# Values loaded a batch per transfer into the slots of two experts' second weights, which are then loaded behind the loop

**Trace summary.** The page is one execution under the profiler, slowest core; times in us unless marked ns, Lnnn a source line. Parts: engine busy times, 40 slices in busy tenths (PEclk is TensorE's granted clock), DMA queues, the critical chain, the costliest instruction groups (busy, mean ns, idle before and its releaser), DMA issues.

```text
span 453.3 us, 9787 instructions
## 1 busy us (share of the span) xinstructions
PE 423.7 (93%) x3594; PEld 368.0 (81%) x3594; DVE 325.3 (72%) x581; ACT 217.9 (48%) x439; POOL 85.9 (19%) x82
## 2 busy tenths in 40 slices
PE   1999999999999997898699999999999999999995
PEld 1788778878887883253489999999999999999995
DVE  4488887778878875425898777777787777778772
ACT  4356456555665622113654454454454455445441
POOL 4443544455455400000230000000000000000000
PEclk9999999999999998999799999999999999999999
DMA  8588999999999965995000020010001001001001
GB/s 167 108 224 208 259 229 239 249 247 255 228 265 221 231 225 195 372 372 177 1 0 1 0 71 0 2 69 0 0 16 53 0 0 69 0 0 71 0 1 69
DMA packets 122329, 55.49 MB, mean 122 GB/s; under 512 B 104384, under 2 KB 117696, under 8 KB 122304
## 3 DMA queue, kind: packets, MB, share of 16 engines
q1 hardware_dynamic: 122304, 55.15, 45.2%
HBM read 50.38 MB, written 4.72 MB: 122 GB/s over the span
## 4 chain that ended last, share of the span: by engine, by line
PE 87%; DVE 7%; ACT 2%; issue 2%; DMA 1%; POOL 0%; DVEq 0%; POOLq 0%
PE bank L1079 15%; PE bank L1080 15%; PE bank L1081 14%; PE pair_bank L889 9%; PE bank L912 4%; PE bank L901 4%; PE bank L865 3%; PE bank L926 3%; PE bank L1058 2%; PE bank L860 2%; PE bank L1007 2%; PE pair_bank L1058 2%; DVE k_nat L601 2%; PE bank L922 2%; DVE q_nat L600 2%
## 5 line engine op out<-in xcount | busy, mean ns | idle before, releaser
L1079 PE MATMUL bank<-w_hi,g_hi 128*128 128x384 f32 x384 | 130.4, 340 | 3.7 <-DVE g_lo L817 3.7
L1080 PE MATMUL bank<-w_lo,g_hi 128*128 128x384 f32 x384 | 129.9, 338 | 0.0
L1081 PE MATMUL bank<-w_hi,g_lo 128*128 128x384 f32 x384 | 129.1, 336 | 0.0
L807 DVE TENSOR_SCALAR g_e<-g_e 128x512 f32<-128x512 f32 x96 | 46.9, 488 | 44.6 <-ACT g_e L540 44.5
L1079 PEld LDWEIGHTS bank<-w_hi,g_hi 128*128 128x128 f32 x384 | 72.7, 189 | 5.8 <-issue 3.3
L1080 PEld LDWEIGHTS bank<-w_lo,g_hi 128*128 128x128 f32 x384 | 72.8, 189 | 3.8
L1081 PEld LDWEIGHTS bank<-w_hi,g_lo 128*128 128x128 f32 x384 | 72.8, 190 | 0.0
L817 DVE TENSOR_TENSOR g_lo<-g_sb,g_hi 128x512 fp32r<-128x512 f32 x96 | 65.5, 683 | 0.1
L544 ACT ACTIVATE g_hi<-g_sb 128x512 fp32r<-128x512 f32 x96 | 60.0, 625 | 4.6 <-DVE g_sb L812 4.6
L540 ACT ACTIVATE g_e<-bank 128x512 f32<-128x512 f32 x48 | 28.6, 598 | 54.9 <-PE bank L1058 54.9
L540 ACT ACTIVATE g_e<-pair_bank 128x512 f32<-128x512 f32 x48 | 28.7, 597 | 48.0 <-PE pair_bank L1058 48.0
(11 more groups left out here) (128 smaller groups left out, 539.6 us busy)
## 6 DMA issues: line engine op xcount, KB each, us to landing
w_sb<-in_moe_w_dram SPq DMA_DIRECT2D x24, 512.0 KB, 4.8
w_sb<-in_moe_w_dram SPq DMA_DIRECT2D x16, 384.0 KB, 5.6
w_sb<-in_moe_w_dram SPq DMA_DIRECT2D x4, 1536.0 KB, 9.5
f_ring<-in_f_logit_dram SPq DMA_DIRECT2D x24, 192.0 KB, 4.9
q_ring<-in_q_dram SPq DMA_DIRECT2D x24, 192.0 KB, 3.2
k_ring<-in_k_dram SPq DMA_DIRECT2D x24, 192.0 KB, 3.8
v_ring<-in_v_dram SPq DMA_DIRECT2D x24, 192.0 KB, 4.0
out_dram<-o_sb SPq DMA_DIRECT2D x6, 768.0 KB, 3.5
```

The costliest lines, as they stand in the source:

```text
L807: dve.tensor_scalar(g_e[r][:], g_e[r][:], -1.0, 0.0, ALU.add, ALU.min).then_inc(low_done, 1)
L1079: pe.matmul(o, hi, w_hi[:, fc, :], start=fc == 0, stop=False)
L1080: pe.matmul(o, hi, w_lo[fc // (FC2 // 2)][:, fc % (FC2 // 2), :], start=False, stop=False)
L1081: last = pe.matmul(o, lo, w_hi[:, fc, :], start=False, stop=fc == FC2 - 1)
```

**Starting point.**

| what | us |
|---|---|
| time, median of 2 runs | 455.35 |
| span of the profiled execution | 453.3 |
| TensorE busy, whole span | 423.7 (93%) |
| TensorE busy in 20 to 50 us | 29.88 of 30 |
| TensorE busy in 50 to 100 us | 47.82 of 50 |
| TensorE busy in 100 to 150 us | 49.31 of 50 |
| TensorE busy in 210 to 220 us | 6.51 of 10 |
| DMA share in 50 to 100 / 100 to 150 us | 0.99 / 1.00 |
| first matmul of the loop's first chunk (L889) | at 14.18 |
| last layer's first matmul on w_out (L1079) | at 222.05 |

**Reference program.**

```python
# q, k, v, f_logit: (4, 8, 768, 48); x: (3072, 384)
f = 1 / (1 + exp(-f_logit))
for t in range(S):
    state = f[:, :, t, :, None] * state + einsum('bhd,bhe->bhde', k_t, v_t)
    y[:, :, t] = einsum('bhd,bhde->bhe', q_t, state)
x = y.transpose(0, 2, 1, 3).reshape(3072, 384)
logits = x @ phi                              # phi: (384, 32)
slot_input = softmax_over_tokens(logits).T @ x        # 8 experts x 4 slots
for e in range(8):                            # w1: (8, 384, 1024), w2: (8, 1024, 384)
    slot_out[e] = relu(slot_input[e] @ w1[e]) @ w2[e]
x = softmax_over_slots(logits) @ slot_out
out = elu(x @ w_in) @ w_out                   # w_in: (384, 2048), w_out: (2048, 384)
```

**Patch.** The values of a whole batch come in one transfer of 6,144 pieces of 192 bytes, each in a slot of 256 bytes, into one of two buffers. These buffers lie where the second weights of experts 0 and 1 lay, so these two are now loaded behind the loop, ahead of those of experts 2 and 3. Batches 0 and 1 are loaded before the loop, ahead of f of chunk 2 and of phi; batch b + 2 is loaded when the last chunk of batch b has made its output. The loop over batches is written out on all engines, where three of the four ran in a hardware loop before.

```diff
...
     TOK = 512
     TT = TOK // P
     NG = B * S // TOK
-    RING = {"f": 3, "q": 2, "k": 2, "v": 3}
+    RING = {"f": 3, "q": 2, "k": 2}
+    VW = PAIR
     DEEP = 4
     AHEAD = 4
     EGN = P // (B * H)
...
     w_in_rows = w_in.rearrange("(c p) f -> p c f", p=P)
     w_out_rows = w_out.rearrange("(a c p) d -> a p c d", p=P, a=4)
     heads = {n: t.rearrange("b h (c p) d -> b c p h d", p=P) for n, t in
-             (("f", f_logit), ("q", q), ("k", k), ("v", v))}
+             (("f", f_logit), ("q", q), ("k", k))}
+    v_rows = v.rearrange("b h (c p) d -> b p (h c) d", p=P)
 
     ctx = ExitStack()
     with ctx:
...
         w2_sb = [place("w2_sb0", [P, FC1, DM])]
         w_g_at = region(0)
         w2_sb += [place("w2_sb1", [P, FC1, DM])]
+        v_all = [place(f"v_all{i}", [P, H * C, VW], at=[w_g_at + (i - 1) * 4 * FC1 * DM]) for i in range(2)]
         att_at = region(0)
 
         x_sb = place("x_sb", [P, N, DM], at=[x_at])
         w1_sb = place("w1_sb", [P, E * KC, F1], at=[w1a_at])
 
         at = [att_at]
-        ring = {n: [place(f"{n}_ring{i}", [P, H, D], at=at) for i in range(RING[n])] for n in "fqkv"}
+        ring = {n: [place(f"{n}_ring{i}", [P, H, D], at=at) for i in range(RING[n])] for n in "fqk"}
 
         p_lo = [place(f"p_lo{i}", [P, DM], F32R, at=[att_at + i * DM * 4]) for i in range(RING["f"])]
         fall = place("fall", [P, H, D], at=at)
...
 
         f_in = [sem(f"f_in{i}") for i in range(RING["f"])]
         qk_in = [sem(f"qk_in{i}") for i in range(RING["q"])]
-        v_in = [sem(f"v_in{i}") for i in range(RING["v"])]
+        v_in = [sem(f"v_in{i}") for i in range(2)]
         phi_in, w1_in, w_in_in = sem("phi_in"), sem("w1_in"), sem("w_in_in")
         w2_in = [sem(f"w2_in{e}") for e in range(E - 2)]
         w2_late = [sem(f"w2_late{i}") for i in range(4)]
...
 
         def batches(eng, body):
 
-            with eng.Fori(0, B - 1) as b:
-                body(b, False)
-            body(B - 1, True)
+            for b in range(B):
+                body(b, b == B - 1)
 
         def groups(eng, body):
 
...
             def load(names, b, c):
                 for name in names:
                     slot = c % RING[name]
-                    loaded = {"f": f_in, "q": qk_in, "k": qk_in, "v": v_in}[name][slot]
+                    loaded = {"f": f_in, "q": qk_in, "k": qk_in}[name][slot]
                     src = heads[name][bass.ds(b, 1), c].rearrange("a p h d -> (a p) h d")
                     sp.dma_start(ring[name][slot][:], src).then_inc(loaded, 16)
 
+            def load_v(b):
+                sp.dma_start(v_all[b % 2][:, :, 0:D], v_rows[b]).then_inc(v_in[b % 2], 16)
+
             load("fqk", 0, 0)
             load("fqk", 0, 1)
-            load("vf", 0, 2)
-            load("v", 0, 0)
-            load("v", 0, 1)
+            load_v(0)
+            load("f", 0, 2)
+            load_v(1)
             sp.wait_ge(zero_ok, 8)
             for par in range(2):
                 sp.dma_start(phi_sb[PAIR * par:PAIR * par + D, :, :],
...
                     if not (last and c + 3 >= C):
                         sp.wait_ge(k_scaled, n + 2)
                         load("qk", b + (c + 3) // C, (c + 3) % C)
-                        sp.wait_ge(y_done, n + 1)
-                        load("v", b + (c + 3) // C, (c + 3) % C)
                     sp.dma_start(w1_sb[:, bass.ds(n, 1), :].rearrange("p a f -> p (a f)"),
                                  w1_rows[bass.ds(n, 1)].rearrange("a p f -> p (a f)")).then_inc(w1_in, 16)
                     if c < KC:
                         cols = bass.ds(b * (F2 // B), F2 // B)
                         sp.dma_start(w_in_sb[:, c, cols], w_in_rows[:, c, cols]).then_inc(w_in_in, 16)
-                    elif c < KC + 2:
-                        e, rows = c - KC, bass.ds(b * (FC1 // B), FC1 // B)
-                        sp.dma_start(w2_sb[e][:, rows, :], w2_rows[e][:, rows, :]).then_inc(w2_in[e], 16)
+                    if c == C - 1 and b + 2 < B:
+                        sp.wait_ge(y_done, n + 1)
+                        load_v(b + 2)
             batches(sp, body)
 
             def general(_):
...
             flag = read_flag(sp)
             sp.wait_ge(lg_kept, N)
             if_unsafe(sp, flag, general)
-            for e in (2, 3):
+            for e in range(4):
                 sp.dma_start(w2_sb[e][:], w2_rows[e]).then_inc(w2_in[e], 16)
             sp.wait_ge(parts_done, 1)
             for e in (4, 5):
...
                 for c in range(C):
                     n = b * C + c
                     more = not (last_batch and c == C - 1)
-                    values = ring["v"][c % 3]
+                    values = v_all[b % 2][:, :, 0:D].rearrange("p (h c) d -> p c h d", c=C)[:, c]
                     pe.wait_ge(q_ready, n + 1)
                     pe.wait_ge(k_ready, n + 1)
                     for par in range(2):
...
                         for h in range(H):
                             pe.matmul(head(ps_y, h), head(state, h), head(q_t, h), start=h < 2, stop=False,
                                       skip_group_check=True)
-                    pe.wait_ge(v_in[c % 3], 16 * (b * (C // 3) + c // 3 + 1))
-                    tick(pe)
+                    if c == 0:
+                        pe.wait_ge(v_in[b % 2], 16 * (b // 2 + 1))
+                        tick(pe)
                     if c < C - 1:
                         for h in range(H):
                             last = pe.matmul(head(ps_u, h), k_nat[c % 2][:, h, 0:D], values[:, h, :],
...
             turn_c(1)
             pe.wait_ge(hid_t_kept, 2)
             for e in range(4):
-                pe.wait_ge(w2_in[e], 16 if e >= 2 else 16 * B)
+                pe.wait_ge(w2_in[e], 16)
             second_layer(0)
             turn_hidden(1)
             turn_so(0)
```

**After the run.** The kernel now needs 6.5% more time.

The kernel takes 484.78 us after the change (two runs, 483.98 and 485.59) against 455.35 before: a ratio of 1.0653, 95% interval 1.0608 to 1.0698. It is slower by 29.4 us. The profiled execution spans 483.9 us against 453.3.

The account below looks back on a forecast made before the run. The prediction took TensorE to pace the attention loop and DMA to bound the stretch behind it. From 455.4 us it took 4 off and added 6.5 (start), 2 (decay rows) and 6.5 (behind the loop): 466 us, range 457 to 475.

Parts of the forecast that it names:

- the start: Before the loop: nine more old-size value transfers delay phi by about 9 us, TensorE's wait absorbs part; 6 to 7 us longer.
- the stretch behind the loop: Behind the loop: 3.1 MB of weights land later data by 8.4 us, moving so_t's producer chain by about 6.5 us.
- the loop's stalls: In the loop: the later batch loads stand in front of decay rows twice, about 1 us each, 2 us in all.
- The loop's gain: In the attention loop: TensorE sets the pace, so only its idle time can return; 4 us taken off.
- the other side named in the prediction: Start and loop: the start's burst hides entirely, the freed loop returns 8.4 us, cancelling the tail's delay; 454 us.

**Why the prediction was wrong.**

The direction, slower, was right, the amount was not: 466 us were forecast, with 475 as the upper end, and 484.78 measured. The forecast's largest terms were the start and the stretch behind the loop, 6.5 us each; the largest measured one was the loop's stalls, which it put at 2 us. **The main cause of the 29.4 us is that a batch of values, 1.18 MB in pieces of 192 bytes, goes to the DMA engines in one go, before the loop and at the end of a batch, where it keeps them busy for some 7 us at the 165 to 169 GB/s of these stretches, so that phi and the rows of decays land late.** TensorE's first matmul of the loop waits for phi; a row of decays is a transfer of 0.8 KB in every chunk, which must land before GpSimd can write the next one. With values sent a chunk at a time at the old points of the program, all else as changed, the kernel took 462.82 us; with the second weights of experts 0 and 1 not loaded at all besides, 454.6, about as before the change (455.35, and 457.15 in runs beside it). In the profiled spans that is 21.8 us for the concentration of the values and 9.2 us for the weights behind the loop.

- **The stalls in the loop: 2 us were forecast, 13.0 measured (7.1 and 5.9 us). This term failed worst.** The forecast took a batch ahead of a decay row as a short delay of about 1 us. At the first of the two points the row was ready at 67.77 us and was issued at 74.39 us, since the issuer was held for 7.60 us in the next transfer, f; GpSimd then idled 7.40 us and TensorE 2.39 us. The second half of the cost stood in no term: behind that idle time TensorE's granted clock was 0.58 over the next chunk, 1.2 GHz instead of 2.4 for most of it, and the chunk took 10.5 us instead of 6.4.
- **The start: 6 to 7 us were forecast, 10.4 measured.** The mechanism was right, phi behind two batches, but it was under-sized twice. Nine more chunks' worth of values were put at 1 us each; at 1.18 MB in 7.1 us (at 166 GB/s) a sixth of a batch takes 1.2, so nine take 10.7. And a part was to be absorbed by TensorE's wait before the loop, which absorbed next to nothing: phi's issue ended 10.7 us later than before (21.68 instead of 11.02 us), and TensorE stood idle for 11.18 us until phi landed.
- **The loop's gain: 4 us were forecast, 2.1 measured** (13.0 of stalls less the 10.9 by which the loop grew). An undisturbed chunk takes 6.4 us before and after. The loop was paced by TensorE, and a DMA share of 1.00 beside it didn't make it a DMA-bound stretch. For that reason the other side named in the prediction, a start that hides and 8.4 us given back by the freed loop, had no ground; with values sent a chunk at a time, and 3.1 MB less in the loop, it was shorter by 0.4 us.
- **Behind the loop: 6.5 us were forecast, 8.9 measured to the last layer's first matmul on w_out.** The main term stands: 3.1 MB more at 373 GB/s brought the second quarter of w_out 8.3 us later against the loop's last chunk, and since ScalarE splits it before it evicts the second expert group, the turned output of that group (so_t) came 6.5 us later. What was left out is the clock again: TensorE idled 4.65 us for it instead of 0.61, and the 24 matmuls behind it took 4.82 us at a granted clock of 0.57, where they took 2.78 at 1.00. With values a chunk at a time and the two loads left out, that wait was 0.61 us and these matmuls took 2.78 us again, and all but 0.8 us of the 9.3 by which the whole stretch behind the loop had grown went.
- **That order in the queue explains the stalls was my first reading of the two traces, and it fell.** With the batches on a queue of their own, issued by ScalarE, the kernel took 483.29 us: the decay row at the end of batch 0 was issued at once and then took 10.34 us to land, against a median of 3.5 us over all rows of that run. The Trainium skill says on its page "DMA: Bandwidth & Descriptors", section "Issuing engines are not separate DMA queues", that transfers run on the same 16 DMA engines whichever engine starts them. This trace agrees, with the 10.34 us. The row stood behind f and w1 in its own queue, as the other rows did; that the values slowed these two, and not the row itself, is not excluded.
- **Nor is it the size of one transfer.** With six transfers of a chunk each, issued back to back where the batch stood, the kernel took 484.35 us. With a batch of the loop in two halves, three chunks apart, it took 481.13: the two old points, at the end of a batch, cost 0.7 us and nothing; two new points, in chunks that also load w_in, cost 5.2 and 2.0. So at one place the stall grows with the bytes that stand together, but the place counts too, and what sets its share is open.

The low rate goes with the small pieces: the first two slices of the kernel after show 167 and 165 GB/s, where the pieces have 192 bytes, against 373 GB/s for the weights behind the loop. No run here changed their size. The page "DMA: Bandwidth & Descriptors" of the Trainium skill, section "Why small descriptors are slow (HBM only)", gives small descriptors from HBM a lower rate; this trace agrees, with these numbers.

**What to carry to other kernels.**

Where a tiny transfer with its round trip lies in a loop's chain (here a row of decays), a large load is paid by that row's delay and not by its share of bandwidth: spread it in portions that fit the slack of the row at the place where they go, and don't expect a second queue to protect it. Count an idle gap inside a busy stretch of TensorE twice, once for itself and once for the work behind it at the lower clock. (At the start this wasn't so: TensorE idled 11.18 us, but the loop's first chunk took 9.3 us before the change too.) Where engines evict in program order, look what a later-landing load stands ahead of: here splitting w_out for the last layer held up an eviction for which TensorE waited 4.65 us.

**What the runs showed of the hardware.**

After a chunk in which TensorE was busy for 7.05 of 9.44 us, with 2.39 us of idling in one gap, the granted clock over the next chunk was 0.58, and that chunk took 4.1 us more than another, over one and a half times the gap itself. Behind the loop, 24 matmuls took 4.14 to 5.35 us in the five kernels in which TensorE had just waited 4.64 or 4.65 us, and 2.78 us in the two in which it had waited 0.61. A batch sent as one transfer is also recorded in fewer packets, 103,493 in all against 122,244 when it is sent a chunk at a time, and moved no faster: the first two slices show 167 and 165 GB/s with one transfer and 163 and 168 with six, and the spans are 483.9 and 482.5 us. And an issue on a hardware queue isn't always free: the transfer behind a batch in the same queue held its issuer for 6.5 to 7.6 us, which delays whatever that engine was to issue next. With the batch on ScalarE's queue the same transfer in the loop, f, was issued in 0.37 us, though the DMA engines were busy then too; only the fourth and fifth issues behind, k and w1, were then held, for 3.20 and 3.67 us.
